# Attention with two expert layers: the routing rounds are spread evenly over the first three groups, and one split moves from GpSimd to VectorE

### What is the reference?

```python
# attention with 4 sink keys and a window of 128, output x of 1536 tokens x 512
logits = x @ w_gate                      # 8 experts
order = np.argsort(-logits.flatten())
for idx in order:                        # best pairs first
    tok, e = idx // E, idx % E
    if assigned[tok] >= 0 or counts[e] >= cap:   # cap = 192 tokens
        continue
    assigned[tok] = e
    counts[e] += 1
for e in range(E):
    out[assigned == e] = np.maximum(x[assigned == e] @ w1[e], 0) @ w2[e]   # 512 -> 1024 -> 512
# dense layer (FFN) on all tokens
h = out @ w_in                           # 512 -> 2048
g = np.maximum(h, 0) + alpha * np.minimum(h, 0)
result = g @ w_out                       # 2048 -> 512
```

### What was edited?

In groups 0 to 2 the routing gets one and the same program: round 2j + 3 runs beside the FFN of group j (j = 0, 1), its 12 columns spread over nine blocks instead of six blocks of two, and ends beside the first expert of the next group; round 2j + 2 runs beside the second expert of group j and ends in the FFN. The split `g_lo` goes from GpSimd to VectorE, ahead of `split_wo`. In the second experts most compares stand ahead of the `y_lo` splits, and in the first experts of groups 1 and 2 two compares stand ahead of the third `y_lo`. The keys of rounds 4 and 6 are now stored and loaded beside the first expert of groups 1 and 2. ScalarE rounds `wi_hi` of block 2 ahead of `g_neg` of block 0, and `wo_hi` of blocks 0 and 1 during the second expert. The gathers move accordingly. The diff below is cut: most removed lines of the old schedule, which the kernel above shows, are left out.

```diff
-        KEYS_BESIDE_FFN = (3, 6)
+        KEYS_BESIDE_FFN = (3, 5)
...
                         split_wi(j, f + 2)
-                    pool.wait_ge(g_hi_done, FC * j + f + 1)
-                    nc.gpsimd.tensor_tensor(out=g_lo[:, f % 3, :], in0=g[:, f % 2, :],
-                                            in1=g_hi[:, f % 3, :].bitcast(F32), op=ALU.subtract)\
-                      .then_inc(g_split, 1)
-                    if j == 0 and f == 7:
-                        gather(2)
-                    if j == 1 and f == 1:
-                        gather(4)
-                    if j == 2 and f == 1:
-                        gather(6)
-                    if j == 2 and f == 7:
+                    if j < NG - 1 and f == 6:
+                        gather(2 * j + 2)
+                    if j == 2 and f == 10:
                         gather(7)
-                if j == 1:
...
-                if j == 0:
-                    gather(3)
+                if j < 2:
+                    gather(2 * j + 3)
...
+            def wo_top(j, f):
+                wait_above(act, down_done, FC * j + f - 1)
+                nc.scalar.copy(wo_hi[:, f % 2, :], w_out[:, f, :]).then_inc(wo_hi_done, 1)
...
-                    if r == 2 and f == 0:
-                        store_keys(4)
-                    if r == 2 and f == 3:
-                        load_row(4)
+                    if r in (2, 4) and f == 5:
+                        store_keys(r + 2)
+                    if r in (2, 4) and f == 7:
+                        load_row(r + 2)
                 if e == 1:
                     for f in range(2):
                         wi_top(j, f)
+                        wo_top(j, f)
...
-                    if r == 3 and m == 2:
-                        store_keys(5)
-                    if r == 3 and m == 3:
-                        load_row(5)
...
                 for f in range(FC):
                     act.wait_ge(up_done, FC * j + f + 1)
+                    if f == 0:
+                        wi_top(j, 2)
                     nc.scalar.activation(g_neg[:, :], UP_BANK[f % 2][:, 0:GS], ACT.Relu, scale=-1.0).then_inc(neg_turned, 1)
                     act.wait_ge(neg_turned, FC * j + f + 2)
                     nc.scalar.mul(g_neg[:, :], g_neg[:, :], neg_alpha[:, f:f + 1]).then_inc(neg_ready, 1)
-                    if f + 2 < FC:
+                    if 0 < f < FC - 2:
                         wi_top(j, f + 2)
                     act.wait_ge(g_ready, FC * j + f + 1)
                     wait_above(act, down_done, FC * j + max(f - 2, 0))
                     nc.scalar.copy(g_hi[:, f % 3, :], g[:, f % 2, :]).then_inc(g_hi_done, 1)
-                    wait_above(act, down_done, FC * j + f - 1)
-                    nc.scalar.copy(wo_hi[:, f % 2, :], w_out[:, f, :]).then_inc(wo_hi_done, 1)
-                    if j == 0 and f == 4:
-                        store_keys(3)
-                    if j == 0 and f == 5:
-                        load_row(3)
-                    if j == 1 and f == 12:
-                        store_keys(6)
-                    if j == 1 and f == 13:
-                        load_row(6)
+                    if f >= 2:
+                        wo_top(j, f)
+                    if j < 2 and f == 4:
+                        store_keys(2 * j + 3)
+                    if j < 2 and f == 5:
+                        load_row(2 * j + 3)
...
+            def filled(r):
+                slots(r)
+                for tiles in HALVES:
+                    picks(r, tiles)
             def experts(j):
                 r = 2 * j
                     y_rest(0, 3)
                     wanted(2)
                     move_tokens(0)
...
+                    for c in range(3):
                         compare(2, c)
...
+                elif j < NG - 1:
+                    first_filler(r + 1)
+                    assign(r + 1)
+                    close(r + 1)
+                    wanted_key(r + 2)
+                    filled(r + 1)
+                    token_numbers(r + 1)
+                    wanted(r + 2)
+                    y_rest(r, 0)
+                    y_rest(r, 1)
+                    compare(r + 2, 0)
+                    compare(r + 2, 1)
+                    y_rest(r, 2)
+                    compare(r + 2, 2)
+                    y_rest(r, 3)
+                    move_tokens(j)
+                else:
                     for m in range(DC):
...
+                        y_rest(r, m)
+                    move_tokens(j)
+                    for m in range(DC):
+                        y_rest(r + 1, m)
+                    return
+                for c in range(3, 9):
+                    compare(r + 2, c)
+                y_rest(r + 1, 0)
+                for c in range(9, 11):
+                    compare(r + 2, c)
+                y_rest(r + 1, 1)
+                compare(r + 2, 11)
+                y_rest(r + 1, 2)
+                fillers(r + 2)
+                first_filler(r + 2)
+                y_rest(r + 1, 3)
+            COLUMNS = {f: range(c, c + n) for f, c, n in ((7, 0, 1), (8, 1, 2), (9, 3, 1), (10, 4, 1), (11, 5, 2), (12, 7, 1),
+                                                          (13, 8, 1), (14, 9, 2), (15, 11, 1))}
+            def routing_beside_ffn(j, f):
+                ra, rb = 2 * j + 2, 2 * j + 3
+                if j == NG - 1:
+                    return
+                if f == 0:
+                    assign(ra)
+                if f == 2:
+                    close(ra)
+                    if j < 2:
+                        wanted_key(rb)
+                if f == 3:
+                    slots(ra)
+                    if j < 2:
+                        wanted(rb)
+                    else:
+                        assign_rest()
+                if f in (4, 5):
+                    picks(ra, HALVES[f - 4])
+                if f == 6:
+                    token_numbers(ra)
+                if f in COLUMNS and j < 2:
+                    for c in COLUMNS[f]:
+                        compare(rb, c)
                 if j == 2:
...
+                    if f == 7:
+                        close(7)
                     if f == 8:
...
+                        filled(7)
                     if f == 10:
...
                         token_numbers(7)
             def ffn(j):
...
+                def split_g(f):
+                    dve.wait_ge(g_hi_done, FC * j + f + 1)
+                    nc.vector.tensor_tensor(out=g_lo[:, f % 3, :], in0=g[:, f % 2, :],
+                                            in1=g_hi[:, f % 3, :].bitcast(F32), op=ALU.subtract).then_inc(g_split, 1)
                 for f in range(FC):
                     if f:
+                        split_g(f - 1)
                         split_wo(f - 1)
-                    before_block(j, f)
                     u = UP_BANK[f % 2][:, 0:GS]
                     dve.wait_ge(neg_ready, FC * j + f + 1)
-                    wait_above(dve, g_split, FC * j + f - 1)
+                    wait_above(dve, g_hi_done, FC * j + f - 1)
                     nc.vector.scalar_tensor_tensor(out=g[:, f % 2, :], in0=u, scalar=0.0, in1=g_neg[:, :],
                                                    op0=ALU.max, op1=ALU.add).then_inc(g_ready, 1)
                     routing_beside_ffn(j, f)
+                split_g(FC - 1)
                 split_wo(FC - 1)
+                if j < 2:
+                    fillers(2 * j + 3)
...
+                if r % 2 and r < 7:
+                    if 4 <= done <= 8:
+                        count(r + 1, int(done) - 4)
+                    if 8.5 <= done < 12:
+                        count(r + 1, int(2 * done) - 12)
+                    if done == 12:
+                        across(r + 1)
+                if r in (2, 4):
+                    if done == 1:
+                        spread(r + 1)
+                    if done == 3:
+                        before_and_loads(r + 1)
+                    if done == 6:
...
-                        pick_tokens(6)
+                        pick_tokens(r + 1)
+            COLUMNS = {f: range(c, c + n) for f, c, n in ((8, 0, 1), (9, 1, 2), (10, 3, 1), (11, 4, 1), (12, 5, 2), (13, 7, 1),
+                                                          (14, 8, 1), (15, 9, 2), (16, 11, 1))}
...
             def routing_after_up(j, f):
...
+                if j < NG - 1:
                     if f == 0:
...
+                        spread(2 * j + 2)
                     if f == 2:
...
+                        before_and_loads(2 * j + 2)
+            def routing_beside_ffn(j, f):
+                ra, rb = 2 * j + 2, 2 * j + 3
+                if j == NG - 1:
+                    return
+                if f == 6:
+                    pick_tokens(ra)
+                if j < 2:
+                    if f == 3:
+                        turn_keys(rb)
+                    if f in COLUMNS:
+                        for c in COLUMNS[f]:
+                            count(rb, c)
+                    if f == FC + 1:
```

(120 more changed lines are left out.)

### What does the profiler show before the change?

One profiled execution on the slowest core, in us unless ns is written; L12 is line 12 of the kernel. 1 busy time (PEld: TensorE's weight loads), 2 busy tenths in 40 slices (PEclk: granted clock), 3 DMA queues, 4 the chain that ended last, 5 costly groups with the idle time before them and its releaser, 6 DMA issues.

```text
span 689.6 us, 13101 instructions
## 1 busy us (share of the span) xinstructions
PE 644.9 (94%) x5062; PEld 567.7 (82%) x5062; DVE 399.4 (58%) x1082; ACT 301.7 (44%) x704; POOL 279.4 (41%) x275
## 2 busy tenths in 40 slices
PE   7799999889997899999999999999999999999995
PEld 3688888557976788889898788899988989999994
DVE  6578887977654497962856997654256430013331
ACT  4777774102111365542125455511276652236662
POOL 6877770000011256533014645410175632037663
PEclk9899999999999899999999999999999999999998
DMA  7367653534170062009008005310643001000001
GB/s 239 136 225 259 252 187 117 206 106 164 71 243 1 1 243 72 1 1 355 6 3 303 9 1 182 132 48 2 243 142 126 24 1 47 0 1 1 1 0 46
DMA packets 31285, 72.37 MB, mean 105 GB/s; under 512 B 2940, under 2 KB 3000, under 8 KB 31224
## 3 DMA queue, kind: packets, MB, share of 16 engines
q1 hardware_dynamic: 27232, 60.69, 24.9%
q0 software_dynamic: 2048, 6.29, 2.9%
q10 hardware_dynamic: 1944, 4.56, 1.9%
HBM read 65.22 MB, written 6.32 MB: 104 GB/s over the span
## 4 chain that ended last, share of the span: by engine, by line
PE 76%; DVE 9%; DMA 3%; ACT 3%; issue 3%; POOL 1%; POOLq 0%; ACTq 0%; DVEq 0%
PE bank L1566 18%; PE bank L1555 18%; PE bank L1430 12%; PE bank L1423 10%; DVE beats L867 5%; PE bank L1263 3%; PE bank L1344 3%; PE bank L1209 2%; PE bank L1284 2%; PE bank L1227 2%; DMA key_row<-key_t 2%; DVE ties L876 1%; DMA rank_row<-key_row 1%; PE bank L1400 1%; PE bank L1325 1%
## 5 line engine op out<-in xcount | busy, mean ns | idle before, releaser
L544 POOL TENSOR_TENSOR wi_lo<-w_in,wi_hi 128x512 fp32r<-128x512 f32 x64 | 86.6, 1356 | 250.0 <-ACT wi_hi L679 249.8
L867 DVE TENSOR_SCALAR beats<-rank_row,key 128x512 bf16<-128x512 f32 (+11 forms) x173 | 113.3, 684 | 8.3 <-PE bank L1346 8.2
L559 POOL TENSOR_TENSOR g_lo<-g,g_hi 128x384 fp32r<-128x384 f32 x64 | 80.7, 1261 | 28.8 <-ACT g_hi L733 28.8
L1566 PE MATMUL bank<-wo_hi,g_lo 128*128 128x512 f32 x192 | 76.0, 396 | 0.0
L1566 PE MATMUL bank<-wo_lo,g_hi 128*128 128x512 f32 x192 | 75.7, 394 | 0.0
L1566 PE MATMUL bank<-wo_hi,g_hi 128*128 128x512 f32 x192 | 75.5, 393 | 0.0
L1167 DVE TENSOR_TENSOR wo_lo<-w_out,wo_hi 128x512 fp32r<-128x512 f32 x64 | 51.7, 808 | 36.0 <-ACT wo_hi L735 35.8
L1177 DVE SCALAR_TENSOR_TENSOR g<-bank,g_neg 128x384 f32<-128x384 f32 x64 | 35.5, 554 | 63.2 <-ACT g_neg L728 63.1
L726 ACT ACTIVATE g_neg<-bank 128x384 f32<-128x384 f32 x64 | 31.4, 491 | 83.3 <-PE bank L1555 81.7
L1555 PE MATMUL bank<-y_hi,wi_hi 128*128 128x384 f32 x256 | 59.0, 352 | 3.3 <-POOL wi_lo L544 3.3
L614 ACT ACTIVATE prob<-neg_s,neg_max 128x260 f32<-128x260 f32 x96 | 49.1, 512 | 25.8 <-DVE neg_max L791 24.8
(11 more groups left out here) (165 smaller groups left out, 1414.1 us busy)
## 6 DMA issues: line engine op xcount, KB each, us to landing
w_a<-moe_w SPq DMA_DIRECT2D x8, 1024.0 KB, 7.7
w_a<-moe_w SPq DMA_DIRECT2D x4, 2048.0 KB, 13.0
w_b<-moe_w SPq DMA_DIRECT2D x8, 1024.0 KB
w_b<-moe_w SPq DMA_DIRECT2D x4, 2048.0 KB, 13.4
k_raw<-k_t SPq DMA_DIRECT2D x11, 512.0 KB, 4.9
q_raw<-q_t SPq DMA_DIRECT2D x11, 512.0 KB, 4.0
w_in<-moe_w_in SPq DMA_DIRECT2D x8, 512.0 KB, 5.0
w_out<-moe_w_out SPq DMA_DIRECT2D x8, 512.0 KB, 4.5
```

Source lines behind the costliest of these rows:

```text
L544: nc.gpsimd.tensor_tensor(out=wi_lo[:, f % 2, :, :], in0=w_in[:, :, f * P:(f + 1) * P], in1=wi_hi[:, f % 2, :, :].bitcast(F32), op=ALU.sub ...
L559: nc.gpsimd.tensor_tensor(out=g_lo[:, f % 3, :], in0=g[:, f % 2, :], in1=g_hi[:, f % 3, :].bitcast(F32), op=ALU.subtract)\
L867: return nc.vector.tensor_scalar(out=beats[:, c % 3, lo:hi], in0=rank_row[:, lo:hi], scalar1=key[:, c:c + 1], scalar2=None, op0=op)
L1566: last = nc.tensor.matmul(DOWN_BANK[t][:, :], a[:, f % 3, t * P:(t + 1) * P], w[:, f % 2, :], start=(f == 0 and n == 0), stop=(f == FC - 1 ...
```

### What were the times without the change?

| | before |
|---|---|
| time, median | 691.16 us |
| the profiled execution: time / span | 691.31 us / 689.6 us |
| PE / DVE / ACT / POOL busy in the span | 644.9 / 399.4 / 301.7 / 279.4 us |
| first FFN (group 0), 232.57 to 312.16 us | 79.59 us |
| experts of group 1, 312.16 to 366.26 us | 54.10 us |
| second FFN, 366.26 to 447.00 us | 80.74 us |
| experts of group 2, 447.00 to 498.58 us | 51.58 us |
| third FFN, 498.58 to 568.94 us | 70.36 us |
| experts of group 3, 568.94 to 612.93 us | 43.99 us |
| fourth FFN, 612.93 to 680.87 us | 67.94 us |
| POOL g_lo, 64 of 1261 ns | 80.7 us |
| DVE wo_lo, 64 of 808 ns | 51.7 us |
| DVE g, 64 of 554 ns | 35.5 us |
| ACT g_neg (first of its two steps), 64 of 491 ns | 31.4 us |

### Did it help?

New time over old: 0.9881, so faster.

The changed kernel takes 682.89 us (median of 4 runs, 682.34 to 683.84) against 691.17 us before in the same session: a ratio of 0.9881, 95% interval 0.9864 to 0.9898. It is 8.3 us faster, and the spans of the profiled executions differ by 9.0 us (689.6 and 680.6).

A forecast was written before the change was run, and what follows sets the result against it. The prediction took TensorE to bound the kernel where the change acts, leaving only waiting to win. Its terms summed as 691.2 - 3 - 4.5 + 4 = 687.7 us, range 683.5 to 692.5.

The forecast's parts named there:

- 3 us back at the starts of the FFNs: Four FFN starts: block 2 waits 3.3 us for wi_lo; rounding wi_hi ahead of both g_neg steps gives back about 3 us.
- 4.5 us back in the two FFNs beside which compares and counts run: First two FFNs: nine blocks instead of six give VectorE room even with g_lo, so waiting and lost clock fall, 4.5 us.
- 4 us lost in the experts of groups 1 and 2: Key store and row load begin later; two compares and the third y_lo delay the next expert, about 3.5 us per group.
- 10.6 us of waits for compares "in all": Counts behind the attention wait 10.6 us for compares; about 4 us put on two FFNs with the second's lost clock.
- GpSimd's load is off the path: Moving g_lo from GpSimd to VectorE lightens GpSimd's load, which is off the path; no gain given.
- a late row of keys would hold back y_lo: Groups 1 and 2: row at about 23.5 us, first expert over at about 23; compares (2.6 us) and third y_lo follow.
- The waits that the prediction set against the loss: Experts of groups 1 and 2: 2.4 and 0.9 us of existing waiting, set against about 3.5 us lost in each group.

### Why was the prediction right in direction and wrong in size?

The prediction said 687.7 us (683.5 to 692.5), and the kernel takes 682.9 us. The direction was right, the size too small, and the time lies below the range. It had three terms: 3 us back at the starts of the FFNs, 4.5 us back in the two FFNs beside which compares and counts run, and 4 us lost in the experts of groups 1 and 2.

**The main cause of the outcome was not among its terms.** It is a meeting of two engines' orders in the second expert of group 0. Before, VectorE did y_lo ahead of a compare, and TensorE counted that very column directly behind the product that y_lo reads. TensorE waited 2.12 us at each of three columns, 6.4 us in all, and its clock fell as low as 0.67 after the waits, which cost some 3.4 us more; the stage took 36.7 us and now takes 27.1. With nothing but VectorE's compares put ahead of y_lo, the old kernel took 681.8 us. With nothing but TensorE's counts put half a product later, it took 682.8 us. Each alone equals the full change (682.9) within the intervals. With VectorE's old order put back into the changed kernel it still took 683.1 us, as the later counts were enough.

**The step that failed: 10.6 us of waits for compares "in all", of which about 4 us, with lost clock, were given to the two FFNs.** 6.4 of the 10.6 us lay in the second expert of group 0, whose order the diff changes; the prediction has no term for that stage, which puts it at nothing. It gave 9.6 us. A second miss, told below, went the other way and hid part of the first: the experts of groups 1 and 2 lost 9.5 us and not 4. That the forecast is off by 4.8 us and not by more is luck in this respect.

**The FFNs were forecast right in kind and nearly in size.** The two beside which compares and counts run went from 79.5 to 76.1 and from 80.6 to 76.1 us with no idle time of TensorE left. All four together gave 7.4 us, where 3 and 4.5 were forecast. With g_lo back on GpSimd the two took the same 76.1 us: as the prediction said, GpSimd's load is off the path. VectorE had the room for it, 59.9 us busy in 76.1.

**The start of the FFNs, "about 3 us", was right for the change but not for the reason given.** Block 2 of the `up` products began 5.6 to 5.7 us into an FFN before and 4.8 to 4.9 us now, 0.8 us less in each of four. But with wi_hi put ahead and nothing else the kernel took 690.1 us against 690.6, no difference: waits for g of block 0 and behind a key store took the place of the first, 2.6 us in all against 3.3, and the four FFNs were as long in sum as before. In the full change wo_hi of blocks 0 and 1 and that key store are out of the way as well; which of them frees the rest was not tried.

**The experts of groups 1 and 2: the sign was right, the mechanism and the size wrong.** Forecast were 4 us lost, as a late row of keys would hold back y_lo. The row came 23.3 us after the start of the stage, as forecast (23.5). VectorE waited 4.36 us for it, but TensorE did not: it was held up already. (The waits that the prediction set against the loss, 2.4 and 0.9 us, are 1.8 and 0.6 us of idle time of TensorE in the trace; with these the term would have been some 4.6 us.) What held it up is the gather of the second expert's tokens, for which the prediction had no term. In group 1 it is issued 14.7 us into the stage, where before it was 8.1, and lands in 8.2 us, beside 4 MB of weights and the row, which fill the DMA engines. Before, it took 7.5 us beside the same traffic and was still 4.0 us early (in group 2 it was issued 1.5 us ahead of the stage). TensorE now waited 8.4 us in the two groups and then ran at the lower clock. With those weights cut to 64 KB a piece the gather landed in 3.3 us and the kernel took 669.5 us, 13.4 less. So the slow landing of a gather that is issued late costs 12.9 us in the two groups; the experts there lost 9.5 us in all, as without it they would be 3.4 us shorter than before. Against these 9.5 us stand the 7.4 us that the four FFNs gave: outside group 0's second expert the change nets about nothing, 682.9 us against 681.8 with VectorE's order in that expert alone, intervals overlapping. Whether the row by itself would cost 2 us was not tried with the weights in place; that is an estimate, from the row at 23.3 us, two compares of 1.3 us each and y_lo, against the 24.2 us that the first expert takes without waits.

The Trainium skill, in "TensorE: Matmul & The Clock Gate", Part 1, section "What's actually happening", says that the throttled clock is the default and that activity releases it. The traces agree: the granted clock fell to 0.50 with waits of 1.21 and 3.08 us and came back to 1.00 in a stretch of work without gaps.

### What carries over to other kernels?

Where two engines interleave a main stream with side work, lay their two orders side by side: an item must not stand behind stage n's result on one engine and directly behind stage n on the other. Half a product of distance was nearly enough here, and on which engine the item was moved mattered little (the stage took 27.0 us with VectorE's order changed and 28.8 with TensorE's). Price every wait of the profile by the place where it stands before dividing a total among the stages you happen to look at. And when a transfer is moved to a later place, ask how long it takes beside the large transfers there and how soon it is read: this gather was nearly as slow before (7.5 us against 8.2), and harmless there, issued 6.6 us earlier in the stage.

### What did the runs show of the hardware?

The DMA engines moved 379 GB/s over 6 us at a busy share of 1.05 when 4 MB of weights, a broadcast row of 768 KB and a gather ran together; the gather then took 8.2 us to land, and 3.3 us where the weights were nearly gone and the row came earlier. The row took 8.3 us and 4.2 us. All of this is for one place of one kernel; the share of each transfer in the slowing was not separated. By the Trainium skill, "DMA: Bandwidth & Descriptors", section "Specifications", the fabric's ceiling is 435 GB/s; the 379 of this trace stay under it.

Short waits of TensorE can cost more than their length: 4.3 us of waiting for the gather were followed by 32 matmuls in 7.26 us that take 5.37 us in the run without the wait, and the stage was 6.9 us longer. But not each does: one wait of 1.33 us in the first FFN left the clock at 1.00 in the kernel before, and in the same FFN with only VectorE's order in the stage ahead changed the mean clock of the 10 us around it was 0.84 and the FFN 1.5 us longer.

The split g_lo took 708 ns on VectorE against 1261 ns on GpSimd. But VectorE's small compares stretch beside GpSimd's work, as in the changed kernel (its timeline: two lines of VectorE, the first without and the second with GpSimd at work, then GpSimd's own):

```profile
340.42 0.34 DVE L866 SCALAR_TENSOR_TENSOR ties<-rank_row,key,tri_after 128x128 bf16<-128x128 f32 x1
...
342.19 1.43 DVE L866 SCALAR_TENSOR_TENSOR ties<-rank_row,key,tri_after 128x128 bf16<-128x128 f32 x1
```

```profile
342.20 2.55 POOL L544 TENSOR_TENSOR wi_lo<-w_in,wi_hi 128x512 fp32r<-128x512 f32 x2 [29.15 <-ACT wi_hi L669]
```

The same instruction took 0.34 us alone and 1.43 us when it began together with wi_lo: 1.09 us more, somewhat less than one wi_lo takes (2.55 us for two). The Trainium skill, "SBUF — State Buffer", section "SBUF: two separate sides", states that the port pair that VectorE and GpSimd share goes as an exclusive lock for a whole instruction to whichever starts first, a GpSimd instruction or a VectorE instruction in a 2-port mode or with two SBUF inputs, as this one has, and that the other is blocked. This pair of rows agrees with such a wait; the two starts lie 0.01 us apart, too close to tell from them which was first.
